# Loads with waits for landings between them, most of them as far as the third store of y, in a linear-attention, gated-MLP and channel-mix kernel

## Chip, cores and metric

The kernel runs on one NeuronCore of one Trainium2 chip. The metric is the device time of one execution in microseconds. Five engines work side by side: TensorE (PE), VectorE (DVE), ScalarE (ACT), GpSimd (POOL) and SyncE (SP). In this kernel nearly all DMAs are issued by SP, in the order of its program.

## The reference

For two batches, eight heads, 768 tokens and head size 48 it computes a linear attention with a decaying state, then a gated MLP with a spatial gate, then a channel mix:

```python
for t in range(S):                       # attention, per batch and head
    cur = einsum('bhd,bhe->bhde', u[None] * kt, vt)
    y[:, :, t] = einsum('bhd,bhde->bhe', rt, state + cur)
    state = wt[:, :, :, None] * state + einsum('bhd,bhe->bhde', kt, vt)
# x = y by token [2, 768, 384]; gated MLP with w_in [384, 1024], w_sg [768, 768], w_out [512, 384]
h = gelu(x @ w_in); u, v = h[..., :512], h[..., 512:]
v_s = einsum('ts,bsd->btd', w_sg, layernorm(v) * g_ln) + b_sg[None, :, None]
x = x + (u * v_s) @ w_out
# channel mix with w_k [384, 1024], w_v [1024, 384], w_r [384, 384]
xk, xr = mu_k * x + (1 - mu_k) * x_prev, mu_r * x + (1 - mu_r) * x_prev
return sigmoid(xr @ w_r) * (relu(xk @ w_k) ** 2 @ w_v)
```

All inputs and the output are float32.

## The kernel before

**Stages.** The attention runs over NP = 8 pairs of heads. A pair goes through six levels (0 to 5), on which parts of the score matrix of doubled size are made, and then through its states and outputs. The work is laid out in 22 numbered slots. In slot s the pair q is at level s - 2q, so up to three pairs are in work at once, and a new pair begins every two slots (a slot pair). The lists `pe_jobs` and `act_jobs` give the order of TensorE's and ScalarE's work in each slot; VectorE follows `pe_jobs`. From slot 16 on groups of the gated MLP for batch 0 ("V", "U") are mixed in; after slot 21 the rest of the MLP and the channel mix follow as dense matmuls (lines 1287 to 1289).

**A slot on each engine.** TensorE transposes w, k and r of the next pair (`turn_job`, L1201), makes the scores of a level (`level_job`, L1277, with a few matmuls on ones before it, L1256), transposes kT (job "kt", L1206), makes the increments of the states (`u_job`, L1224, needs v), the outputs (`yl_job` L1235, `y_job` L1248), and transposes a row tile of w_sg (job "sg", L1211) in slots 7, 9, 11, 13, 14 and 15. ScalarE copies what is transposed (L683 to L698), copies y (`copy_y`, L732) and lays out the rows of a pair three or four slots before their transposes (`lay_rows`, L824: job "row"). VectorE scales k and r for the next level (L929, L936) and takes the scores under a mask (L955, at level 0 L947). kt of pair q stands in slot 2q + 6, where a slot pair is counted from below.

**Weight halves.** Matmuls of the MLP use each weight as a high part (fp32r) and a low part. ScalarE makes the high part (`high_half`, L836), VectorE the low part (`low_half`, L982, waits for the high one). `HIGH_SLOTS` and `LOW_SLOTS` say in which slot each piece is done; ("inv", m) is one half (512 columns) of row tile m of w_in. ScalarE does its pieces where the job "high" stands in the slot, VectorE at the end of the slot. Both wait for the load, `win_in[m]`.

**SP's program.** `load_pair(q)` issues three DMAs of 288 KB (w, k and r of a pair) into one of three raw buffers, and waits beforehand until the buffer's former pair has been laid out (`rows_laid`; `second_rows` for pair 4). `load_v(q)` issues four DMAs of 72 KB each into one of four vt buffers, after that buffer is zeroed by POOL (q < 4) or pair q - 4 is done (`mixed`). `load_sg(t)` brings 384 KB of w_sg into a ring of three, `load_win(m)` 512 KB of w_in. `store_y(q)` waits until y of pair q is copied and writes it to xT in two or three DMAs; `copy_y(q)` on ScalarE waits until y of pair q - 1 has been stored. After the loads of the start SP runs `for q in range(NP)`: store_y(q), load_v(q + 4), load_sg(3 + q) while q < 3, and `load_last_of_mlp()` (parameters and w_out) at q = 3. SP waits for no landing there, except through these semaphores. Its queue of issued DMAs is served by 16 DMA engines, which bring the engines' instructions as well.

## Time and profile before

| | us |
|---|---|
| median of 3 runs | 377.81 |
| lowest and highest of the 3 | 375.28, 378.95 |
| the profiled execution | 378.42 |
| its span, first to last instruction | 376.7 |
| TensorE matmul busy | 359.4 (95% of the span) |
| TensorE weight load busy | 334.9 (89%) |
| VectorE busy | 236.2 (63%) |
| ScalarE busy | 180.3 (48%) |
| GpSimd busy | 73.8 (20%) |
| mean granted TensorE clock | 0.982 of full |

The profile is one execution. Times in its rows are microseconds from the start of the span. A row of the timeline is one instruction or a merged run of them; what stands in brackets is how long the engine was idle before, and who ended that; "issue" means that the engine waited for nothing that the profile shows. Busy times of pipelined matmuls are modelled at their ends. DMAs appear on SP's timeline at their issue, and "us to landing" is from the issue to the last byte's signal.

### The profile page before, as it was taken

What the parts mean: (1) busy time and instruction counts of PE and PEld (TensorE: products, weight loads), DVE (VectorE), ACT (ScalarE), POOL (GpSimd) and SP (SyncE); (2) the same over time, 40 slices, a digit from 0 to 9 for tenths busy, and PEclk for the clock granted to TensorE, in tenths of its full rate; (3) what the DMA queues carried; (4) which work ended last, traced back from release to release, by engine and by line L of the source; (5) the groups of instructions that cost most, each with busy time, mean ns of one, the idle gap of its engine ahead of it and who ended that gap; (6) DMA issues with size and microseconds to landing.
All of it is one profiled execution on the core that took longest, in us unless ns stands there. A gap on an engine that the chain in (4) does not pass through costs nothing.

```text
span 376.7 us, 11220 instructions
## 1 busy us (share of the span) xinstructions
PE 359.4 (95%) x4909; PEld 334.9 (89%) x4909; DVE 236.2 (63%) x399; ACT 180.3 (48%) x310; POOL 73.8 (20%) x113
## 2 busy tenths in 40 slices
PE   8888898999988999999999999999999999999996
PEld 6766787888866889999899999999999999999996
DVE  5887578688886688675453679788953116752111
ACT  3755367577575457611240681388738003753000
POOL 6860102102000000000000026039600001851000
PEclk9998599999999999999999999999999999999999
DMA  7699704224340110200000040050000111000011
GB/s 237 221 266 274 187 3 108 53 60 111 66 117 6 34 25 11 75 2 0 0 2 0 2 167 3 14 217 2 0 2 0 44 42 42 2 0 2 21 58 48
DMA packets 27776, 23.73 MB, mean 63 GB/s; under 512 B 15696, under 2 KB 25296, under 8 KB 27728
## 3 DMA queue, kind: packets, MB, share of 16 engines
q1 hardware_dynamic: 27312, 23.02, 21.4%
q8 instruction: 39, 0.64, 0.7%
q14 instruction: 9, 0.07, 0.1%
q10 hardware_dynamic: 416, 0.00, 0.1%
HBM read 18.29 MB, written 2.36 MB: 55 GB/s over the span
## 4 chain that ended last, share of the span: by engine, by line
PE 89%; issue 4%; ACT 3%; DVE 2%; DMA 1%; ACTq 0%; POOL 0%; DVEq 0%; POOLq 0%
PE ps L1287 22%; PE ps L1289 21%; PE ps L1288 21%; PE ps L1277 9%; PE ps L1201 5%; PE ps L1224 3%; PE ps L1248 2%; PE ps L1206 2%; PE ps L1235 2%; DMA ucol<-in_u_dram 1%; PE ps L1211 1%; PE ps L1256 1%; ACT yT L732 1%; ACT tok_k L824 1%; ACT kU L684 0%
## 5 line engine op out<-in xcount | busy, mean ns | idle before, releaser
L660 POOL TENSOR_TENSOR sq_f<-sq_f 128x384 f32<-128x384 f32 x32 | 33.8, 1071 | 74.9 <-ACT sq_f L802 74.8
L1277 PEld LDWEIGHTS ps<-r,kT 48*64 48x64 f32 x1920 | 33.0, 137 | 11.8 <-issue 9.1
L1277 PE MATMUL ps<-r,kT 48*64 48x32 f32 x1920 | 37.4, 222 | 3.9 <-issue 3.7
L1096 DVE TENSOR_TENSOR ot<-ps,ee 128x384 f32<-128x384 f32 x12 | 6.7, 557 | 54.6 <-PE ps L1289 54.6
L1081 DVE TENSOR_TENSOR sq_l<-sq_f,sq_h 128x384 fp32r<-128x384 f32 x32 | 27.7, 864 | 10.4 <-ACT sq_h L807 10.4
L1288 PE MATMUL ps<-xk_l,wk_h 128*128 128x384 f32 x96 | 32.2, 335 | 0.0
L1289 PE MATMUL ps<-xk_h,wk_l 128*128 128x384 f32 x96 | 32.2, 335 | 0.0
L1287 PE MATMUL ps<-xk_h,wk_h 128*128 128x384 f32 x96 | 32.2, 335 | 0.0
L1289 PE MATMUL ps<-wv_h,sq_l 128*128 128x384 f32 x96 | 32.1, 334 | 0.0
L1287 PE MATMUL ps<-wv_h,sq_h 128*128 128x384 f32 x96 | 32.1, 334 | 0.0
L1288 PE MATMUL ps<-wv_l,sq_h 128*128 128x384 f32 x96 | 32.1, 334 | 0.0
L1288 PE MATMUL ps<-wsg_l,vn_h 128*128 128x384 f32 x96 | 32.1, 334 | 0.0
L1289 PE MATMUL ps<-wsg_h,vn_l 128*128 128x384 f32 x96 | 32.1, 334 | 0.0
L1287 PE MATMUL ps<-wsg_h,vn_h 128*128 128x384 f32 x96 | 32.1, 334 | 0.0
L929 DVE TENSOR_TENSOR kT<-kT,wb 112x384 f32<-112x384 f32 x40 | 22.4, 560 | 13.5 <-PE ps L1277 13.4
L955 DVE COPY_PREDICATED aT<-mask,ps 128x384 f32<-128x384 int8 x40 | 26.5, 663 | 0.0
L779 ACT CAST g_h<-uT 128x384 fp32r<-128x384 f32 x16 | 8.2, 514 | 32.9 <-DVE uT L1048 32.9
L936 DVE TENSOR_TENSOR r<-r,wb 112x384 f32<-112x384 f32 x40 | 22.2, 555 | 0.0
L655 POOL TENSOR_TENSOR wk_l<-wk_raw,wk_h 128x1024 fp32r<-128x1024 f32 x3 | 8.2, 2776 | 67.3 <-ACT wk_h L880 67.3
L807 ACT CAST sq_h<-sq_f 128x384 fp32r<-128x384 f32 x32 | 16.3, 509 | 6.6 <-POOL sq_f L660 6.3
L612 POOL TENSOR_TENSOR wb<-wb 112x192 f32<-112x192 f32 (+3 forms) x32 | 11.8, 378 | 37.8 <-DVE r L936 37.5
L1287 PEld LDWEIGHTS ps<-wv_h,sq_h 128*128 128x128 f32 x96 | 18.0, 188 | 0.0
(158 smaller groups left out, 905.9 us busy)
## 6 DMA issues: line engine op xcount, KB each, us to landing
vt<-in_v_dram SPq DMA_DIRECT2D x32, 72.0 KB, 4.3
sgn<-in_moe_w_sg_dram SPq DMA_DIRECT2D x6, 384.0 KB, 4.8
out_dram<-ot SPq DMA_DIRECT2D x12, 192.0 KB, 1.9
raw_w<-in_w_dram SPq DMA_DIRECT2D x7, 288.0 KB, 6.1
raw_k<-in_k_dram SPq DMA_DIRECT2D x7, 288.0 KB, 5.8
raw_r<-in_r_dram SPq DMA_DIRECT2D x7, 288.0 KB, 6.2
xT<-yT SPq DMA_DIRECT2D x12, 144.0 KB
win_raw<-in_moe_w_in_dram SPq DMA_DIRECT2D x3, 512.0 KB, 7.3
```

Of the source, the lines that this page charges most:

```text
L612: nc.gpsimd.tensor_tensor(blocks(q, 2 * h), pair_of(h, 0, q), pair_of(h, 1, q), ALU.mult).then_inc(w_joined, 1)
L660: nc.gpsimd.tensor_tensor(t, t, t, ALU.mult).then_inc(k_sq, 1)
L807: nc.scalar.copy(sq_h[:, f, c], sq_f[:, f, c]).then_inc(k_high, 1)
L929: nc.vector.tensor_tensor(t, t, pair_of(h, 1, q).unsqueeze(2).broadcast_to([ROWS, S // (2 * h), h]), ALU.mult).then_inc(k_scaled, 1)
L936: nc.vector.tensor_tensor(t, t, pair_of(h, 0, q).unsqueeze(2).broadcast_to([ROWS, S // (2 * h), h]), ALU.mult).then_inc(r_scaled_dve, 1)
L955: ins = nc.vector.copy_predicated(right(aT[q % 4][:, :, :, :].rearrange("p x c t -> p (x c t)"), h), mask[:, l - 1, 0:CH // 2].unsqueeze(1 ...
L1081: nc.vector.tensor_tensor(sq_l[:, f, c], sq_f[:, f, c], sq_h[:, f, c].bitcast(F32), ALU.subtract).then_inc(k_low, 1)
L1201: ins = nc.tensor.transpose(six_apart(dst[0:ROWS], c), tok[q % TOKS][kind][:, c, 0:ROWS], ident[:, :])
L1277: ins = nc.tensor.matmul(to[CHUNK[g], (x * C + c) * cols:(x * C + c + 1) * cols], kU[lo:hi, s] if l == 0 else kT[q % 4][lo:hi, s], rU[lo:h ...
L1287: nc.tensor.matmul(acc, ah, bh, start=(i == 0), stop=False)
L1288: nc.tensor.matmul(acc, ah, bl, start=False, stop=False)
L1289: ins = nc.tensor.matmul(acc, al, bh, start=False, stop=(i == n - 1))
```

## The change

Two things are changed.

1. SP's program. The helpers return the semaphore and value that tell of their last DMA's landing, and `landed(...)` makes SP wait for it before it goes on. Loads that were issued back to back at the start now follow one another, most of them after such a wait. sgn 1 and 2, v 2 and 3, win 1 and 2 move from before the first store of y to behind it; the later loads stand between the stores as far as store_y(4), where v 7 comes last. Each `load_v` from 4 on still waits for `mixed`, and stands one store later than before.
2. The high and low parts of w_in's pieces 0 and 1: ScalarE's from slots 4 and 5 to 6 and 11, VectorE's from slots 4 and 5 to 7 and 12.

No compute instruction and no DMA is added or taken away. The new waits are SP's alone.

```diff
-    HIGH_SLOTS = {("inv", 0): 4, ("inv", 1): 5, ("inv", 2): 13, ("inu", 0): 14, ("inu", 1): 15, ("inu", 2): 16,
+    HIGH_SLOTS = {("inv", 0): 6, ("inv", 1): 11, ("inv", 2): 13, ("inu", 0): 14, ("inu", 1): 15, ("inu", 2): 16,
...
-    LOW_SLOTS = {("inv", 0): 4, ("inv", 1): 5, ("inv", 2): 14, ("inu", 0): 16, ("inu", 1): 17, ("inu", 2): 17,
+    LOW_SLOTS = {("inv", 0): 7, ("inv", 1): 12, ("inv", 2): 14, ("inu", 0): 16, ("inu", 1): 17, ("inu", 2): 17,
...
             def load_pair(q):
...
+                return signal, 16 * ((q - 1) // RAWS + 1)
             def load_v(q):
...
+                return v_in[q % 4], 64 * (q // 4 + 1)
             def load_sg(t):
...
+                return sg_in[t], 16
             def load_win(m):
...
+                return win_in[m], 16
+
+            def landed(load):
+
+                sp.wait_ge(*load)
...
             load_pair(0)
             load_pair(1)
-            load_pair(2)
-            load_pair(3)
+            landed(load_pair(2))
+            landed(load_pair(3))
+            landed(load_v(0))
+            landed(load_pair(4))
             load_win(0)
-            load_v(0)
-            load_win(1)
-            load_pair(4)
-            load_sg(0)
-            load_v(1)
-            load_pair(5)
+            landed(load_sg(0))
+            landed(load_v(1))
+            landed(load_pair(5))
+            landed(load_pair(6))
+            landed(load_pair(7))
+            store_y(0)
             load_sg(1)
+            landed(load_v(2))
+            load_sg(2)
+            landed(load_v(3))
+            landed(load_win(1))
+            store_y(1)
             load_win(2)
-            load_v(2)
-            load_pair(6)
-            load_sg(2)
-            load_v(3)
-            load_pair(7)
-            for q in range(NP):
+            landed(load_sg(3))
+            load_sg(4)
+            landed(load_v(4))
+            store_y(2)
+            load_sg(5)
+            landed(load_v(5))
+            store_y(3)
+            load_v(6)
+            load_last_of_mlp()
+            store_y(4)
+            load_v(7)
+            for q in range(5, NP):
                 store_y(q)
-                if q + 4 < NP:
-                    load_v(q + 4)
-                if q < RING:
-                    load_sg(RING + q)
-                if q == RING:
-                    load_last_of_mlp()
```

## Rows read from the trace of the kernel before

**Rows 1.** The page, part 2 (TensorE's granted clock) and part 4 (chain).

```profile
PEclk9998599999999999999999999999999999999999
...
PE 89%; issue 4%; ACT 3%; DVE 2%; DMA 1%; ACTq 0%; POOL 0%; DVEq 0%; POOLq 0%
```

**Rows 2.** Table by stretches: start:end, length; engines' busy (x instructions); clock, DMA share, GB/s.

```profile
27.00:30.40 3.40, 3.40 (x60) 2.66 (x62) 2.28 (x4) 0.39 (x2) 0.51 (x1) 0.50 1.10 286
...
37.20:47.40 10.20, 9.05 (x135) 7.71 (x137) 5.54 (x10) 3.39 (x6) 1.85 (x4) 0.50 0.73 187
...
55.72:70.49 14.77, 12.93 (x436) 11.04 (x436) 11.24 (x21) 9.91 (x17) 2.44 (x6) 1.00 0.30 71
70.49:83.77 13.28, 12.94 (x436) 11.05 (x437) 11.25 (x21) 9.89 (x17) 2.43 (x6) 1.00 0.34 78
```

**Rows 3.** Timeline of TensorE: start, us, line, what, xcount, [idle before <-releaser].

```profile
25.89 0.82 PE L1277 MATMUL ps<-r,kT 48*64 48x32 f32 x41 [1.13 <-issue]
...
34.11 0.39 PE L1256 MATMUL ps<-ones 128*128 128x512 bf16 x1 [0.79 <-DVE aT L955]
...
35.50 0.30 PE L1277 MATMUL ps<-r,kT 48*64 48x32 f32 x3 [0.17 <-DVE aT L955]
36.24 0.89 PE L1277 MATMUL ps<-r,kT 48*64 48x32 f32 x45 [0.44 <-issue]
37.07 1.30 PE L1206 MATMUL ps<-ident,kT 112*128 112x112 f32 x6
...
43.25 1.11 PE L1277 MATMUL ps<-rU,kU 48*64 48x64 f32 x27 [1.15 <-issue]
...
55.72 0.79 PE L1206 MATMUL ps<-ident,kT 112*128 112x112 f32 x6 [0.23 <-ACT yT L732]
...
65.61 0.45 PE L1235 MATMUL ps<-aT,vt 64*48 64x64 f32 x14 [1.58 <-issue]
```

**Rows 4.** The page, part 3: the DMA queue of instructions: packets, MB, share.

```profile
q8 instruction: 39, 0.64, 0.7%
```

**Rows 5.** DMA queues from 62.2 to 63.2, then from 63.2 to 64.2.

```profile
q1 hardware_dynamic: 81, 0.20, 51.2%
...
q8 instruction: 1, 0.02, 5.8%
```

**Rows 6.** Timeline of SP's DMA issues.

```profile
5.40 0.66 SPq L505 DMA_DIRECT2D raw_r<-in_r_dram  x1
...
59.99 0.61 SPq L528 DMA_DIRECT2D sgn<-in_moe_w_sg_dram  x1
70.47 1.84 SPq L523 DMA_DIRECT2D xT<-yT  x3
```

**Rows 7.** Timeline of VectorE in slots 4, 5 and 8.

```profile
31.93 0.69 DVE L982 TENSOR_TENSOR win_l<-win_raw,win_h 128x512 fp32r<-128x512 f32 x1 [0.76 <-ACT win_h L836]
...
37.54 0.72 DVE L982 TENSOR_TENSOR win_l<-win_raw,win_h 128x512 fp32r<-128x512 f32 x1
...
55.58 0.56 DVE L929 TENSOR_TENSOR kT<-kT,wb 112x384 f32<-112x384 f32 x1 [1.20 <-PE ps L1277]
```

**Rows 8.** Timeline of VectorE, then of TensorE, in slot 13.

```profile
92.35 0.56 DVE L936 TENSOR_TENSOR r<-r,wb 112x384 f32<-112x384 f32 x1
...
92.90 0.90 PE L1277 MATMUL ps<-r,kT 48*64 48x32 f32 x48
```

**Rows 9.** The page, part 6: DMA issues, count, KB each, median us to landing.

```profile
vt<-in_v_dram SPq DMA_DIRECT2D x32, 72.0 KB, 4.3
sgn<-in_moe_w_sg_dram SPq DMA_DIRECT2D x6, 384.0 KB, 4.8
...
raw_r<-in_r_dram SPq DMA_DIRECT2D x7, 288.0 KB, 6.2
...
tok_k<-in_k_dram SPq DMA_DIRECT2D x1, 288.0 KB, 2.9
```

**Rows 10.** Timeline of ScalarE in slot 4: the first rows of pair 4.

```profile
31.78 0.69 ACT L824 COPY tok_w<-raw_w 128x576 f32<-128x576 f32 x1
```

More of the change, by code:

```diff
@@ L502, in load_pair @@
                 for kind, src in (("w", w), ("k", k), ("r", r)) if q else (("k", k), ("r", r), ("w", w)):
-                    to, landed = (raw[(q - 1) % RAWS][kind][:, :], raw_in[(q - 1) % RAWS][kind]) if q else (
+                    to, signal = (raw[(q - 1) % RAWS][kind][:, :], raw_in[(q - 1) % RAWS][kind]) if q else (
                         flat(tok[0][kind])[:, 0:2 * C * D], tok_in[kind])
                     sp.dma_start(to.rearrange("p (x n) -> p x n", x=2),
-                                 src[b, 2 * p:2 * p + 2].rearrange("x (p c) d -> p x (c d)", p=P)).then_inc(landed, 16)
+                                 src[b, 2 * p:2 * p + 2].rearrange("x (p c) d -> p x (c d)", p=P)).then_inc(signal, 16)
+                return signal, 16 * ((q - 1) // RAWS + 1)
             def load_v(q):
```

## The prediction

> **What bounds the kernel now.** I read the page first. Part 4 (the chain that ended last) gives TensorE 89% of the span and "issue" 4%; part 2 shows its granted clock below 0.9 only in slices 4 and 5, of 9.4 us each [rows 1]. So from about 50 us on the kernel is bound by matmuls, and the change does not touch them. The loads, and the two weight halves that move, lie before 112 us. I therefore split the first 100 us with the table by stretches, where the DMA share stands near 1 before 30 and at 0.3 from 56 on [rows 2], and asked the timeline of TensorE for the idle times [rows 3].
>
> The transposes of kT (L1206) mark the start of each slot pair. That of pair 0 starts at 37.07 and that of pair 1 at 55.72: 18.65 us for slots 6 and 7 [rows 3]. The same work takes 14.77 us in slots 8 and 9 and 13.28 in slots 10 and 11, with the same 436 matmuls in both [rows 2]. Slots 8 and 9 hold one stall of 1.58 us put down to "issue" [rows 3], which is about their difference. Slots 6 and 7 lose 18.65 - 13.28 = 5.4 us: 1.15 in a stall of that kind at 43.25 [rows 3], and the other 4.2 because TensorE was granted 1.2 GHz instead of 2.4 GHz from 37.2 to 47.4 [rows 2]. Before the clock fell at 37.2, TensorE had stood idle 0.79, 0.17 and 0.44 us within 3 us: twice for a masked copy of VectorE, once for "issue". Before the fall at 27.0 it had stood idle 1.13 us, for "issue" [rows 3]. This is the price to look at: two short low stretches, the larger worth 4.2 us.
>
> What is "issue"? TensorE's program comes by DMA: the page counts 39 packets of kind instruction on q8 [rows 4]. The stall of 1.58 us ends at 65.61. From 62.2 to 63.2 the data queue q1 takes 51% of the DMA engines, with the sgn load issued at 59.99, and no instruction packet starts; in the next microsecond, where q1 is all but empty, one does [rows 5, 6]. So a fetch seems to be held until the large load ahead of it is done, and TensorE runs dry. The stalls at 25.89, 36.24 and 43.25 [rows 3] also lie where SP had two to four loads outstanding. I read it as likely, not proven.
>
> **The change, part by part.** The sum is made against the profiled execution: 378.42 us, with a span of 376.7. It is 0.6 above the median of 377.81; the three runs differ by 3.7 us, about the size of the larger low stretch.
>
> *Weight halves out of slots 4 and 5.* L982 for win 0 runs at 31.93 after 0.76 us of waiting for ScalarE's L836; the one for win 1 takes 0.72 at 37.54 [rows 7]. Around both VectorE is otherwise continuous, and TensorE waits 0.79 + 0.17 us for its masked copies right behind the first [rows 3]. Without the first, VectorE could go on about 1.1 us sooner (0.76 wait, 0.69 work, less what L1277's end allows), so TensorE gets back those waits: **-0.95 us**. The second lies beside TensorE work in slot 6: nothing more. Bounds: 0 to -2.2 (0.76 + 0.69 + 0.72).
>
> *Where the halves go.* ScalarE's (about 0.6 us each) fall in slots 6 and 11, VectorE's in 7 and 12. At the end of slot 7 VectorE is idle 1.20 us before 55.58 [rows 7], which hides 0.65 us; if TensorE comes faster there, that cover shrinks, and the price is at most 0.7. At the end of slot 12 there is no cover: VectorE is continuous, its L936 ends at 92.35 + 0.56 = 92.91, and TensorE's level starts at 92.90, just in time [rows 8]. What is pushed in before it delays that: **+0.6 us** (bounds 0 and 0.7).
>
> *The clock.* If the 0.79 + 0.17 us of idle time are gone ahead of 37.2 and the fetch in slot 5 meets only load_v(1) (288 KB in small pieces) instead of load_pair(6) and sgn, the clock should hold: **-4.2 us**. Bounds: 0 (it falls anyway, a little later) and -4.2 - 1.7 (half of the 3.4 us at 27.0 too [rows 2]).
>
> *Loads spaced in slots 0 to 6.* SP now waits for landings. The raw_r of pair 2 is issued at 5.40 and takes about 6.2 us [rows 6, 9], so the wait ends near 11.6. From there each step costs its issues plus the last landing. A 288 KB load with little ahead of it landed in 2.9 us, a vt quarter in 4.3 (median), sgn in 4.8 [rows 9]. My estimates from these: pair 3 landed at 16.5, v 0 at 22, pair 4 at 26.5, win 0 and sgn 0 at 32, v 1 at 37, pairs 5, 6 and 7 at 42, 47 and 51.5. Pair 4's rows are first needed at 31.78 [rows 10], and its w lands near 24.5. So nothing is late, and store_y(0), behind all of it on SP, is not due before y is copied near 55.7, at the end of slot 7. The stalls of 1.13, 0.44 and 1.15 us [rows 3] sum to 2.7. At most one group of loads is outstanding now, but one nearly always is. I take half: **-1.35 us** (bounds 0 and -2.7).
>
> *Loads moved behind the stores.* sgn 1 and 2, win 1 and 2, v 2 and v 3 now lie after 55.7, beside sgn 3 to 5, v 4 and v 5, which were there already. Behind SP's waits in that stretch stand store_y(1) and store_y(2): by the same steps (v 2 landed at 63, v 3 at 69, win 1 at 73) store_y(1) goes out near 73 instead of 70.47 [rows 6]. Who waits for it is L732 of the pair after, one slot pair later: hidden. But large loads in this stretch rise from three to seven. Of the three, one made a stall of 1.58 us [rows 3]. Four more at a third of that each: **+2.1 us** (bounds 0 and 4 x 1.58 = 6.3). What covers the others is only that no fetch happens to fall behind them.
>
> Here a rule of the Trainium skill speaks against the whole of it. The page DMA: Bandwidth & Descriptors, section Queues, rings and completion order, says that each DMA engine goes round between the queue rows it has work for, packet by packet. By that, an instruction packet waits for one data packet, however many loads stand in q1, and both fetch terms (-1.35 and +2.1) are nil; the sum would be -4.55 instead of -3.8. The trace disagrees at one place at least: no instruction packet started while q1 was busy before 63.2 [rows 5].
>
> Sum: -0.95 + 0.6 - 4.2 - 1.35 + 2.1 = -3.8 us. From the profiled 378.42 that is 374.6, from the median 374.0. I forecast **374.3 us**.
>
> **The rivals.**
>
> 1. *The clock falls anyway* (0.23). A fetch stall ahead of the same stretch is enough: 1.13 us was before 27.0. The 4.2 us are then not won: -0.95 + 0.6 - 1.35 + 2.1 = +0.4, 378.2 to 378.8 us. For it: one or other of the stalls stays, since a load is nearly always outstanding. Against it: stretches with 1.58 us idle in slots 8 and 9 kept the full clock [rows 2, 3].
>
> 2. *The loads do not hold the fetches* (0.15). TensorE's "issue" is then its own matter, and the spacing changes nothing that waits; what remains is the moved halves, -0.95 + 0.6, with or without the clock: 373.6 or 377.7 us, about as likely. For it: load_v(5) and sgn 4 were in flight in slots 10 and 11 without a stall [rows 2]. This is also what the page's rule would give.
>
> 3. *Slower: stalls in slots 8 to 11* (0.10). Loads of sgn and win come one upon another from 57 to 92, and fetches fall behind them. Each caught one costs 1.58 us; with four more than now and the clock not gained, -0.95 + 0.6 - 1.35 + 6.3 = +4.6, some 382.7 us. It decides from the fourth caught fetch on; up to two, the forecast stands. Against it: each landing waited for leaves the queue empty a while, and two of three escaped before.
>
> 4. *Both low stretches and nearly all early stalls go* (0.11): -0.95 + 0.6 - 4.2 - 1.7 - 2.7 + 1.0 (two late catches of a third each) = -7.95, 369.9 to 370.5 us.
>
> The forecast has the remaining 0.41, with its own range of 371.5 to 376.5. A load that lands too late (pair 4 has the smallest margin, about 7 us) I count within rival 3.
>
> **How the numbers follow.** A measurement of this kernel can tell about 1% from no change: under 374.0 is faster, over 381.6 slower. The forecast lies just on that line, so a bit under half of its chance counts as faster (0.18), with rival 4 (0.11), half of rival 2 (0.07) and some of rival 1's scatter (0.02): 0.38. Slower has rival 3, 0.10. The rest, 0.52, is within 1%. The range has to take in rival 1 and most of the spread to rival 4: 371.0 to 379.2, leaving out rival 3 and the better half of rival 4.
>
> **What the profile after would show.** Right: no low clock between 37 and 47; slots 6 and 7 in 13.3 to 14.8 us; TensorE's waits for L955 in slots 4 and 5 gone; L982 of win 1 ahead of slot 13's first level, and that level about 0.6 us late; fewer "issue" stalls before 50 us, one to three between 57 and 92. Wrong: the clock low for 7 to 10 us somewhere before 50; "issue" stalls where no large load is outstanding; L824 waiting for a landing of raw, which would say that the spacing is too wide; or a sum of "issue" in slots 8 to 11 over 5 us.

## The result, and the profile after

| us | before | after |
|---|---|---|
| median of 20 executions each, taken in turns | 378.10 | 380.03 |
| lowest and highest of the 20 | 373.31, 384.54 | 375.58, 385.50 |
| the profiled execution | 378.42 | 379.80 |
| mean over the 152 executions of the kernel before that ran beside the experiments, and over all 40 of the kernel after | 379.15 | 380.47 |

The ratio is 1.0063 with a 95% interval of 1.0036 to 1.009. The change costs 0.6%: within the 1% that I called no change, but on the other side of it from the forecast, and above the range's 379.2. The ratio leaves out the executions that lie far above a kernel's fastest; here these are the ones with more time at the low clock, which turns out to be part of the matter, so for the experiments I give the mean difference over all executions too.

The page of the kernel after. Part 2 answers to [rows 1], the queues to [rows 4]:

```profile
PEclk9999999899978999999999999999999999999999
...
q1 hardware_dynamic: 27312, 23.02, 21.0%
q8 instruction: 39, 0.64, 0.7%
...
PE 87%; issue 5%; POOL 2%; ACT 2%; DMA 1%; DVE 1%; ACTq 0%; DVEq 0%; POOLq 0%
```

The dip in the clock has left slices 4 and 5 and stands in slices 8, 12 and 13. The traces give the low stretches themselves: 3.4 us at 27.0 and 10.2 us at 37.2 before, and 3.4 us at 71.4, 6.8 at 102.2 and 3.4 at 115.8 after. Both sum to 13.6 us. "issue" is 5% of the chain and was 4%.

The table by stretches of the kernel after, cut at the kT transposes (L1221, which was L1206) as [rows 2] is. Columns: stretch, us, busy us and count of PE, PEld, DVE, ACT and POOL, granted clock, DMA share, GB/s.

```profile
0.00:49.11 49.11, 41.76 (x1195) 34.49 (x1203) 40.45 (x77) 29.47 (x54) 23.90 (x54) 1.00 0.55 161
...
33.77:49.11 15.34, 13.28 (x439) 11.40 (x436) 12.10 (x23) 9.13 (x16) 2.43 (x6) 1.00 0.50 135
49.11:63.31 14.20, 12.77 (x435) 11.04 (x437) 11.26 (x21) 9.91 (x17) 2.44 (x6) 1.00 0.63 171
63.31:79.46 16.15, 14.38 (x436) 12.53 (x437) 11.44 (x21) 10.40 (x18) 2.44 (x6) 0.89 0.50 146
79.46:94.05 14.59, 13.00 (x436) 11.22 (x437) 11.69 (x21) 9.18 (x15) 2.60 (x7) 1.00 0.40 92
...
49.11:129.56 80.45, 71.69 (x2079) 61.48 (x2083) 58.89 (x106) 46.84 (x72) 8.51 (x22) 0.92 0.42 106
```

Slots 6 and 7 take 15.34 us instead of 18.65, at the full clock, and kT of pair 1 starts at 49.11 instead of 55.72: 6.6 us are won by there. Then slots 10 and 11 take 16.15 instead of 13.28 and slots 12 and 13 14.59 instead of 13.28. From kT of pair 1 to kT of pair 6 the kernel before takes 72.53 us (55.72 to 128.25), the kernel after 80.45. All that was won is lost there, and 1.3 us more. The loss has two parts: 3.6 us up to kT of pair 4 (44.94 us instead of 41.33), and 4.3 us from there to kT of pair 6 (94.05 to 129.56, 35.51 us, instead of 97.05 to 128.25, 31.20 us). After kT of pair 6 both take the same 248.4 us.

The timeline of TensorE after, which answers to [rows 3]; start, duration, and in brackets the idle time before with its releaser:

```profile
33.77 0.79 PE L1221 MATMUL ps<-ident,kT 112*128 112x112 f32 x6
...
49.11 0.80 PE L1221 MATMUL ps<-ident,kT 112*128 112x112 f32 x6 [0.23 <-ACT yT L747]
...
58.42 0.45 PE L1250 MATMUL ps<-aT,vt 64*48 64x64 f32 x14 [1.01 <-issue]
...
71.33 0.78 PE L1292 MATMUL ps<-r,kT 48*64 48x32 f32 x18 [1.38 <-issue]
...
88.78 0.33 PE L1250 MATMUL ps<-aT,vt 64*48 64x64 f32 x5 [0.91 <-issue]
...
93.46 0.65 PE L1292 MATMUL ps<-r,kT 48*64 48x32 f32 x27 [0.50 <-issue]
...
101.62 0.30 PE L1292 MATMUL ps<-r,kT 48*64 48x32 f32 x3 [1.46 <-issue]
...
110.16 0.79 PE L1221 MATMUL ps<-ident,kT 112*128 112x112 f32 x6 [0.23 <-ACT yT L747]
```

The idle times put down to "issue" between 50 and 98 us sum to 4.28 us, where the kernel before has 1.95. Two idle times stand right before a fall of the clock, the second behind that stretch: 1.38 us idle until 71.33, low from 71.4; 1.46 us until 101.62, low from 102.2. The third fall, at 115.8, follows 1.85 us idle until 114.75; the kernel before stood idle 1.57 us until 115.03 at the same place in its program, and kept the full clock.

SP's timeline shows what was in flight for the one at 71.33; an issue's duration is the second column:

```profile
66.10 0.33 SPq L534 DMA_DIRECT2D win_raw<-in_moe_w_in_dram  x1
69.67 1.84 SPq L525 DMA_DIRECT2D xT<-yT  x3
71.55 0.58 SPq L534 DMA_DIRECT2D win_raw<-in_moe_w_in_dram  x1
```

And the DMA view of the microsecond 67.8 to 68.8, then of 68.8 to 69.8 (queue and kind: packets, MB, share of 16 engines):

```profile
q1 hardware_dynamic: 90, 0.34, 85.4%
...
q8 instruction: 1, 0.02, 5.9%
q1 hardware_dynamic: 9, 0.00, 2.1%
```

This is the pattern of [rows 5] once more: while win 1 (512 KB, moved into this stretch by the change) fills q1, no instruction packet starts; it does in the microsecond in which q1 is empty, and TensorE goes on at 71.33. The trace's packet record has this one at 69.16, so that is 2.2 us after its start. By the rule of the Trainium skill that the prediction weighed (DMA: Bandwidth & Descriptors, Queues, rings and completion order) a packet would wait for one data packet only; this trace does not agree here either.

### The profile page after: what moved, and what is told of

Its sections match the earlier page's. It is cut to its first block, busy times and chain, and to the rows that moved or that the text cites. A ratio compares the mean times of both kernels' runs of the same rounds, so it can differ in the third digit from the quotient of the medians.

```text
span 378.0 us, 11219 instructions
## 1 busy us (share of the span) xinstructions
PE 358.3 (95%) x4897; PEld 335.7 (89%) x4909; DVE 237.5 (63%) x399; ACT 180.2 (48%) x310; POOL 74.5 (20%) x113
## 3 DMA queue, kind: packets, MB, share of 16 engines
HBM read 18.29 MB, written 2.36 MB: 55 GB/s over the span
## 4 chain that ended last, share of the span: by engine, by line
PE 87%; issue 5%; POOL 2%; ACT 2%; DMA 1%; DVE 1%; ACTq 0%; DVEq 0%; POOLq 0%
PE ps L1302 22%; PE ps L1304 22%; PE ps L1303 21%; PE ps L1292 9%; PE ps L1216 3%; PE ps L1239 2%; PE ps L1250 2%; PE ps L1263 2%; PE ps L1221 2%; POOL wb L627 1%; PE ps L1226 1%; DMA ucol<-in_u_dram 1%; POOL vt L663 1%; ACT yT L747 1%; PE ps L1271 1%
## 5 line engine op out<-in xcount | busy, mean ns | idle before, releaser
L1292 PEld LDWEIGHTS ps<-r,kT 48*64 48x64 f32 x1920 | 33.4, 137 | 13.7 <-issue 11.9
L944 DVE TENSOR_TENSOR kT<-kT,wb 112x384 f32<-112x384 f32 x40 | 23.4, 584 | 19.3 <-PE ps L1292 19.3
L951 DVE TENSOR_TENSOR r<-r,wb 112x384 f32<-112x384 f32 x40 | 23.0, 575 | 0.0
L822 ACT CAST sq_h<-sq_f 128x384 fp32r<-128x384 f32 x32 | 16.3, 510 | 6.6 <-POOL sq_f L675 6.2
```

The source lines that it names most:

```text
L822: nc.scalar.copy(sq_h[:, f, c], sq_f[:, f, c]).then_inc(k_high, 1)
L944: nc.vector.tensor_tensor(t, t, pair_of(h, 1, q).unsqueeze(2).broadcast_to([ROWS, S // (2 * h), h]), ALU.mult).then_inc(k_scaled, 1)
L951: nc.vector.tensor_tensor(t, t, pair_of(h, 0, q).unsqueeze(2).broadcast_to([ROWS, S // (2 * h), h]), ALU.mult).then_inc(r_scaled_dve, 1)
L1292: ins = nc.tensor.matmul(to[CHUNK[g], (x * C + c) * cols:(x * C + c + 1) * cols], kU[lo:hi, s] if l == 0 else kT[q % 4][lo:hi, s], rU[lo:h ...
```

## The experiments

Each experiment ran on one chip beside executions of the kernel before, in part the same ones for several experiments. For each I give the mean difference to those over all executions with its 95% interval, the ratio, and from the profile where the time lies: "late stalls" are the idle times of TensorE put down to "issue" between 50 and 98 us (before: 1.95; in kernels with a weight half in slot 12 up to 0.6 us of it comes from that half, as the first experiment shows), "pairs 1 to 6" is the time between their kT transposes (before: 72.53, after: 80.45), with "pairs 1 to 4" (41.33, 44.94) and "pairs 4 to 6" (31.20, 35.51) as its parts. "Low clock" is, for each execution, 2 x (1 - mean granted clock) x its time, in us: the time spent at 1.2 GHz instead of 2.4; as a mean over executions it is 18.1 (+-1.2) for the kernel before and 18.0 (+-2.5) after.

Two questions are asked. Is it the size of the loads in slots 8 to 13 that costs (fetches held behind them), or the new order of SP (v one store later, its waits, the parameters)? And is the time at the low clock changed, moved, or a matter of the single execution?

**One part alone: the halves.** The kernel before with the two lines of slots only.

```diff
-    HIGH_SLOTS = {("inv", 0): 4, ("inv", 1): 5, ...
+    HIGH_SLOTS = {("inv", 0): 6, ("inv", 1): 11, ...
-    LOW_SLOTS = {("inv", 0): 4, ("inv", 1): 5, ...
+    LOW_SLOTS = {("inv", 0): 7, ("inv", 1): 12, ...
```

> SP's program of before; only the high and low parts of w_in's pieces 0 and 1 move (ScalarE to slots 6 and 11, VectorE to 7 and 12). Theory F (instruction fetches are held behind large loads, TensorE runs dry, and the idle time brings its clock down): the loss of the changed kernel comes from the loads, so this one is at or a little under before: -0.95 + 0.6 us, a ratio of 0.995 to 1.001, with the stalls put down to issue as before (25.9, 36.2, 43.3, 65.6). Rival H (the halves at slots 7 and 12 carry the loss): slower by 1 to 2.4 us, a ratio of 1.003 to 1.007.

Measured: -0.76 us (+-2.08), ratio 1.0014 (0.9968 to 1.006). At slot 13, where I feared 0.6 us:

```profile
88.63 0.90 PE L1277 MATMUL ps<-r,kT 48*64 48x32 f32 x48
```

The level begins 9.41 us after the slot pair's kT at 79.22; before it was 92.90 - 83.77 = 9.13 [rows 8]. That is 0.3 us, but not all: slots 12 and 13 together take 13.86 us (79.22 to 93.08) instead of 13.28 (83.77 to 97.05), since the transposes of w_sg behind the level are late as well. VectorE and TensorE there, in the kernel before and then here:

```profile
93.28 0.56 DVE L920 TENSOR_TENSOR r<-ps,wT 112x384 f32<-112x384 f32 x1
93.94 0.85 PE L1211 MATMUL ps<-ident,sgn 128*128 128x128 f32 x6
```

```profile
89.32 0.55 DVE L920 TENSOR_TENSOR r<-ps,wT 112x384 f32<-112x384 f32 x1
89.97 0.84 PE L1211 MATMUL ps<-ident,sgn 128*128 128x128 f32 x6 [0.44 <-issue]
```

In both, the transposes start 0.10 us after this instruction of VectorE ends, and the half has pushed it back by 0.6 us; the profile puts TensorE's idle time down to "issue". The six other profiles with the half in slot 12 and no large stall near it show the same 13.87 us, and the second profile of the kernel before 13.28. So the half costs the 0.6 us that I feared. Over the executions the halves can't be told from nothing, and the clock still fell in this profile, for 3.4 us at 26.2 and 6.8 at 36.5: moving them does not hold it.

**The late loads of w_sg made small.** The kernel after; w_sg's tiles 1 to 5 bring 16 KB instead of 384 (the MLP then works with a wrong w_sg).

```diff
-    sp.dma_start(sgn[:, t % RING, :], w_sg[t * P:(t + 1) * P, :])...
+    sp.dma_start(sgn[:, 1, 32 * t:32 * t + 32], w_sg[t * P:(t + 1) * P, 0:32])...   # t >= 1
```

> The changed kernel, but the row tiles 1 to 5 of w_sg are not loaded: 16 KB each is, and TensorE transposes tile 0 in their place. Same instructions on all engines, 1.84 MB less in the queue between 53 and 92 us. Theory F: the stalls near 58, 71 and 89 us (1.01, 1.38, 0.91 us) go, and with the one at 71 the low clock behind it (1.7 us): 3 to 5 us faster than the changed kernel, 1 to 3 us under before, a ratio to before of 0.992 to 0.997. Rival R (a fetch waits for one data packet at most, so stalls are TensorE's own): stalls of the same number and size, time as the changed kernel, 1.004 to 1.009.

Measured: -2.24 us (+-1.78), ratio 0.9983 (0.9942 to 1.0023), low clock 10.8 us. Late stalls 3.49; the largest, 1.69 us until 73.43, now stands behind win 1, which is still whole. The mean lies where held fetches say, 1 to 3 us under before; the ratio does not (expected 0.992 to 0.997), and the largest stall was expected to go. Pairs 4 to 6 still take 35.31 us here, as in the kernel after.

**Without the waits.** The kernel after, in which `landed` waits for nothing.

```diff
-                sp.wait_ge(*load)
+                return load
```

> The changed kernel with its order of loads, but SP waits for no landing. Theory F: the loads of slots 0 to 6 pile up again, early stalls of some 2 to 3 us and a low clock before 50 us come back, while the late part keeps its seven large loads: slower than the changed kernel by 1 to 4 us, a ratio to before of 1.008 to 1.017. Rival R: no change against the changed kernel, 1.004 to 1.009.

Measured: +1.78 us (+-1.85), ratio 1.0099 (1.0055 to 1.0143). Late stalls 5.69, the largest 2.23 us until 75.91; early ones (12 to 50 us) 2.93, and the clock was low for 6.8 us from 36.2, as expected. This is the highest ratio of all, but its interval overlaps that of the kernel after: taking the waits out gains nothing, so they are not what costs. Whether they help is not shown.

**The same loads small in the kernel before** (w_sg's tiles 3 to 5, those that follow a store).

```diff
-    sp.dma_start(sgn[:, t % RING, :], w_sg[t * P:(t + 1) * P, :])...
+    w_ = S if t < 3 else 32
+    sp.dma_start(sgn[:, t % RING, 0:w_], w_sg[t * P:(t + 1) * P, 0:w_])...
```

> The kernel before, but of row tiles 3 to 5 of w_sg only 32 columns are loaded (16 KB each). Three large loads fewer between 60 and 93 us. Theory F: the stall of 1.58 us at 65.6 goes, nothing before 60 changes: 1 to 2 us faster than before, ratio 0.995 to 0.998. Rival R: the stall stays and the ratio is 0.998 to 1.002.

Measured: -2.78 us (+-1.88), ratio 0.9989 (0.9937 to 1.0041). The stall of 1.58 us before 65.61 [rows 3] is gone and late stalls are 1.0 us. That proves little: the stall is missing as well from the second profile of the kernel before and from the one with the halves alone, where the sgn loads are whole, and the ratio missed what was expected (0.995 to 0.998). What speaks for a held fetch is the packet itself: it started 7.5 us behind kT of pair 1 in the first profile (63.21, kT at 55.72) and 5.4 us behind it in the second (59.18, kT at 53.79), where nothing stalled.

**v one store earlier.** The kernel after with v 4 behind store_y(1), v 5 behind store_y(2), v 6 before store_y(3), v 7 behind it: the rival that the order of v costs.

```diff
             store_y(1)
-            load_win(2)
+            load_v(4)
             landed(load_sg(3))
+            load_win(2)
             load_sg(4)
-            landed(load_v(4))
             store_y(2)
-            load_sg(5)
-            landed(load_v(5))
-            store_y(3)
+            load_v(5)
+            landed(load_sg(5))
             load_v(6)
+            store_y(3)
+            load_v(7)
             load_last_of_mlp()
             store_y(4)
-            load_v(7)
```

> The changed kernel with v 4 to v 7 one store earlier, where the kernel before has them (v 7 behind store_y(3), v 6 ahead of it); all waits up to store_y(1) as they are. It tests where the loss of slots 14 to 17 comes from (kt of pair 4 to kt of pair 6 takes 35.5 us in the changed kernel, 31.2 before). Theory V (v 7 issued at 111, into the first dense group, and v 6 beside parameters and w_out at 95 to 104 hold the fetches there and let the clock fall at 102 and 116): that stretch goes back to 31 to 32 us, 3 to 4 us faster than the changed kernel, ratio to before 0.994 to 0.999. Rival P (the parameters' small packets and w_out do it, which stand where they stood): the stall of about 1.5 us near 101.6 stays, the stretch takes 34 to 36 us and the ratio 1.003 to 1.008.

Measured: +0.36 us (+-1.86), ratio 1.0039 (0.9985 to 1.0093). Late stalls 5.96, and TensorE stood idle longer than anywhere else. SP's timeline of this kernel, then TensorE's:

```profile
81.37 0.33 SPq L534 DMA_DIRECT2D win_raw<-in_moe_w_in_dram  x1
81.75 0.43 SPq L530 DMA_DIRECT2D sgn<-in_moe_w_sg_dram  x1
...
84.11 2.74 SPq L517 DMA_DIRECT2D vt<-in_v_dram  x4
86.90 1.18 SPq L530 DMA_DIRECT2D sgn<-in_moe_w_sg_dram  x1
```

```profile
89.11 0.33 PE L1250 MATMUL ps<-aT,vt 64*48 64x64 f32 x5 [3.49 <-issue]
```

The instruction packet ahead of this stall started at 86.26, behind win 2, sgn 4, store_y(2) and most of v 5, and before sgn 5 was issued. Right after the stall, from 90.2 on, the clock was low for 13.7 us. So the new order brought large loads together at another place, and the test is not clean: pairs 4 to 6 take 33.66 us (after 35.51, before 31.20), of which 7.5 us are still at the low clock. That v's place costs is neither shown nor ruled out by it.

**The same, with the parameters and w_out later** (behind store_y(4) and store_y(5)): the rival that these cost.

```diff
             load_v(7)
-            load_last_of_mlp()
             store_y(4)
+            load_last_of_mlp()
             for q in range(5, NP):
                 store_y(q)
+                if q == 5:
+                    load_wout()
```

> As the run before (v 4 to v 7 one store earlier), and the parameters behind store_y(4), w_out behind store_y(5), in the stretch of dense matmuls. Theory V: no further gain in kt of pair 4 to kt of pair 6, 31 to 32 us, ratio 0.993 to 0.999. Rival P: only this one loses the stall near 101 to 104; the stretch falls to 31 us, ratio 0.992 to 0.998, and it is 2 us or more under the run before.

Measured: +0.42 us (+-2.25), ratio 1.0008 (0.9958 to 1.0057). The stall of 1.46 us near 102 is still there, as 1.18 us until 105.64, but the clock did not fall behind it, and pairs 4 to 6 take 30.77 us, as in the kernel before. The time did not follow: late stalls are 5.64 us, and the clock was low for 10.2 us from 32.6. Neither rival is confirmed over the executions.

**Both kernels again**, unchanged, as a measure of how much one profile can say.

> The changed kernel once more, for a second profile. Theory F with chance (where a fetch meets a load, and when the low clock falls, differ between executions): early gain again (kt of pair 1 at 49 to 52 us), late loss again (kt of pair 1 to kt of pair 4 43 us or more, against 39.8 for three times 13.28), but the low stretches at other places. Rival (fixed places): the low stretches again at 71, 102 and 116.

> The kernel before once more, for a second profile. Theory F: kt of pair 1 at 53 to 56 us with one or two low stretches before 50, kt of pair 1 to kt of pair 4 in 40 to 42 us, kt of pair 4 to pair 6 in 30 to 32. If kt of pair 1 comes at 50 or sooner here, the early gain was one execution's luck.

Measured: after +1.71 us (+-3.53), ratio 0.9966 (0.989 to 1.0042); before -2.79 us (+-2.33), ratio 0.9938 (0.988 to 0.9996), which is the same kernel on both sides, eight executions against 35: intervals of so few executions can miss. The pattern in the trace repeats all the same. Stretches to kT of pair 1 and from there to pair 6, kernel before again:

```profile
0.00:53.79 53.79, 45.38 (x1195) 37.48 (x1203) 40.14 (x78) 30.09 (x55) 23.84 (x54) 0.90 0.71 208
53.79:125.17 71.38, 65.78 (x2078) 56.27 (x2083) 58.00 (x105) 46.46 (x71) 8.51 (x22) 1.00 0.31 73
```

and kernel after again, the second stretch:

```profile
49.52:131.55 82.03, 74.67 (x2078) 64.03 (x2083) 58.75 (x106) 46.85 (x72) 8.50 (x22) 0.88 0.41 104
```

Late stalls are 1.43 us before and 4.44 after. Pairs 4 to 6 take 31.20 us before, to the hundredth as in the first profile, and 38.57 after. The clock fell in the kernel after at 101.0, with another stall of 1.46 us until 101.02: 8.0 us behind kT of pair 4, where it was 8.1 in the first profile, and 8.1 with the small w_sg. That fall is no matter of chance places.

**The kernel before with one large load more behind each of the first three stores** (w_in's tile 2, brought again into its own place).

```diff
             for q in range(NP):
                 store_y(q)
+                if q < 3:
+                    sp.wait_ge(win_in[2], 16 * (q + 1))
+                    load_win(2)
```

> The kernel before, but SP loads the 512 KB of w_in's tile 2 three times more, one each behind store_y(0), store_y(1) and store_y(2) (56 to 90 us); ScalarE reads it in slot 13 as before. Nothing else changes and no engine waits for the copies sooner. Theory F (large loads in slots 8 to 13 hold instruction fetches): stalls put down to issue between 50 and 98 us rise from 1 to 2 us to 4 us or more, kt of pair 1 to kt of pair 4 from 40 to 41.3 to 43 us or more, ratio 1.004 to 1.012. Rival R (stalls are TensorE's own, or only SP's waits matter): stalls and stretch as before, ratio 0.998 to 1.002.

Measured: +0.79 us (+-2.69), ratio 1.0042 (0.9978 to 1.0106). Late stalls 1.9 us, as before, where 4 us or more were expected: three large loads more, added to the kernel before, brought no more stalls in this profile. Pairs 1 to 4 take 43.42 us instead of 41.33 and 40.18, with a low stretch of 3.4 us behind a stall of 1.14 us until 81.87. As a test of what a large load costs, it is a miss for held fetches in the stalls and inconclusive in the time. This profile also has the longest low stretch of all, 30.7 us from 28.2 on, which lies ahead of the first store and so ahead of anything this edit adds.

**Early loads spaced, late ones as before.** After's waits up to pair 7, but sgn 1, sgn 2, win 1, v 2 and v 3 packed between them, win 2 last, and then the stores with v 4 to 7 and sgn 3 to 5 as in the kernel before.

```diff
-            landed(load_v(0))
+            load_v(0)
...
-            landed(load_sg(0))
+            load_sg(0)
             landed(load_v(1))
+            load_sg(1)
             landed(load_pair(5))
+            load_v(2)
             landed(load_pair(6))
+            load_sg(2)
+            landed(load_win(1))
+            load_v(3)
             landed(load_pair(7))
+            load_win(2)
             store_y(0)
+            load_v(4)
+            load_sg(3)
+            store_y(1)
...
```

> The halves moved as in the change; waits for landings only ahead of store_y(0), with sgn 1 and 2, v 2 and 3, win 1 and 2 back there, stacked two or three to a wait; behind store_y(0) the order of before (v, then sgn), no waits. Theory F: it keeps most of the early gain (kt of pair 1 at 49 to 52.5 us against 53.8 to 55.7) and the late part of before (kt of pair 1 to pair 4 in 40 to 42 us, pair 4 to pair 6 in 30 to 32): 2 to 4 us faster than before, ratio 0.989 to 0.995. If instead the early gain came from there being fewer loads in slots 0 to 7 at all, kt of pair 1 comes at 53 or later and the ratio is 0.997 to 1.003.

Measured: +0.08 us (+-1.84), ratio 1.0017 (0.9974 to 1.0059). Late stalls went down to 2.36 us, but store_y(0) came too late. SP's timeline and then TensorE's:

```profile
61.90 1.22 SPq L525 DMA_DIRECT2D xT<-yT  x2
```

```profile
67.92 1.38 PE L1221 MATMUL ps<-ident,kT 112*128 112x112 f32 x6 [4.20 <-ACT yT L747]
```

ScalarE's copy of the next pair (L747) waits for the store, and TensorE's kT for ScalarE: 4.20 us, and a low stretch of 10.2 us from 66.4 on. Pairs 4 to 6 take 30.35 us. The wait may have taken what the late loads gave back; the next order but one asks that.

**Late loads tiny.** The kernel after with small w_sg as above, v from 2 on as one of its chunks, and win 1 and 2 moved ahead of pair 3's landing (so that MLP and attention compute with wrong data).

```diff
+            load_win(1)
+            load_win(2)
             landed(load_pair(3))
...
-            landed(load_win(1))
             store_y(1)
-            load_win(2)
```

> The changed kernel with its early waits, but hardly any data behind store_y(0): w_in's tiles 1 and 2 are loaded ahead of the first wait, of w_sg's tiles 1 to 5 only 16 KB each (TensorE transposes tile 0 instead), of v 2 to 7 only one chunk in six. Parameters and w_out stay. Theory F: no fetch is held between 55 and 98 us; kt of pair 1 to kt of pair 4 takes 40 to 41 us (3 x 13.28 and up to 0.6 for the half in slot 12) against 43.5 to 45 in the changed kernel, kt of pair 4 to pair 6 30 to 32; ratio to before 0.980 to 0.990, which is the price of all late holding. Rival W (the loss comes with the new program itself: the halves in slots 11 and 12, or the place of instructions): 43 us or more there, ratio over 1.000.

> The changed kernel with hardly any data behind store_y(0), once more (w_in's tiles 1 and 2 ahead of the first wait, 16 KB each of w_sg's tiles 1 to 5, one chunk in six of v 2 to 7). Theory F (late loads hold fetches): the mean time with low clock taken out is 1 us or more under that of the changed kernel run beside it. Rival W (the loss is not the late loads): within 0.5 us of it.

Measured: +1.37 us (+-3.75) and +0.90 us (+-3.41), six executions each, medians 379.72 and 379.76: the expectation was missed twice, although late stalls were only 1.7 and 2.66 us. The second profile shows one reason:

```profile
63.07 1.51 PE L1230 MATMUL ps<-ident,sgn 128*128 128x128 f32 x6 [2.46 <-DMA sgn<-in_moe_w_sg_dram]
```

Another megabyte at the start pushed SP's whole chain back: store_y(0) went out at 58.99 and sgn 1 at 60.25, TensorE waited 2.46 us for it, and in this profile the clock was low for 13.7 us from 60.8 on. The edit changed two things at once. It does not account for the miss: the first profile has neither the wait nor a stall over 1.84 us, and its 372.4 us are the fastest of six executions whose median is 379.72. The last experiment asks the same with win 1 and 2 left in their place.

**The order mended.** From the one above (early spaced, late as before), with v 3 and pair 7 behind store_y(0), win 2 behind store_y(1), and one wait, for v 5.

```diff
             landed(load_win(1))
+            store_y(0)
             load_v(3)
             landed(load_pair(7))
-            load_win(2)
-            store_y(0)
             load_v(4)
             load_sg(3)
             store_y(1)
-            load_v(5)
+            load_win(2)
+            landed(load_v(5))
```

> As the kernel with early waits and the late order of before (e10), whose store_y(0) went out at 61.9 us behind the landings of pair 7 and let ScalarE wait 4.2 us: now store_y(0) stands ahead of v 3 and pair 7, and w_in's tile 2 behind store_y(1). Theory F: the 4.2 us go; kt of pair 1 at 49 to 52, pair 1 to pair 4 in 41 to 43 us, pair 4 to pair 6 in 30 to 32; ratio 0.990 to 0.998. If bytes in flight simply move their price from the early to the late stretch, 43 to 45 us there and a ratio of 0.998 to 1.006.

> The mended order (e12) once more: early waits, store_y(0) in time, late part in the order of before without waits. If its gain is real: ratio 0.992 to 0.998 again and a mean 1 to 3 us under before on the same chip. If it was chance: ratio 0.998 to 1.004.

Measured: -1.67 us (+-2.31), ratio 0.9953 (0.9904 to 1.0001), and -3.23 us (+-2.33), ratio 0.9978 (0.9931 to 1.0025); the mean of the two is -2.45 us (+-1.6), with a low clock of 8.7 us (+-2.9) against 18.1. Both ratios' intervals reach 1. Its second profile:

```profile
0.00:48.28 48.28, 42.81 (x1203) 34.14 (x1203) 40.31 (x77) 29.53 (x54) 23.92 (x54) 1.00 0.63 177
48.28:126.61 78.33, 70.75 (x2083) 60.38 (x2083) 58.57 (x106) 46.98 (x72) 8.52 (x22) 0.93 0.40 100
```

This is the version that beats both in the mean: the early gain stays, and pairs 1 to 6 take 78.33 us (77.13 in the first profile) instead of 80.45. The gain on the kernel after does not lie in slots 8 to 13: pairs 1 to 4 take 46.41 and 47.85 us (after 44.94, 43.46 and 51.64), more than was expected, and late stalls are 4.50 and 3.71 us. It lies behind kT of pair 4, where pairs 4 to 6 take 30.72 and 30.48 us at the full clock.

**The kernel after, a third time.**

> The changed kernel a third time. If the loss of 0.6% is real: mean 0.5 to 3 us over before on the same chip, low stretches of 15 to 20 us a run as before has, and 0.8 to 1.8 us more with them taken out. If it was chance: within 0.5 us with them taken out.

Measured: +3.25 us (+-2.31), ratio 1.0057 (1.0017 to 1.0096). kT of pair 1 at 49.61, pairs 1 to 6 in 86.60 us (4 to 6 in 34.96), late stalls 5.27 (one of 2.09 us until 60.68, one of 1.66 until 93.80, each right before a low stretch: 6.8 us from 60.4, 13.7 from 94.6).

**More matmuls on ones in the kernel before**, ahead of the levels: the rival that the clock falls for want of such filling, whatever the loads.

```diff
-            **{(q, 1): 2 for q in range(3, NP)}}
+            **{(q, 1): 3 for q in range(3, NP)}, **{(q, l): 1 for q in range(2, NP) for l in (3, 5)}}
```

> The kernel before with 17 more matmuls on ones (one more at level 1 of pairs 3 to 7, one each at levels 3 and 5 of pairs 2 to 7), about 0.22 us each, 3.7 us in all if nothing hides them. Theory C (low stretches begin where TensorE is idle among small matmuls, and its idle time there is what decides): low stretches fall from 18 us to under 9 us a run, worth about 3.4 us, so the mean stays within 1.5 us of before, and its spread shrinks. Rival: low stretches stay at 15 to 20 us and the time rises by 2 to 4 us.

Measured: +1.56 us (+-1.82), ratio 1.004 (1.0009 to 1.0072); low clock 14.3 us against 16.3 of the kernel before beside it, where under 9 were expected. If the clock gains at all, the added work costs more.

**Small w_sg and v, everything else as after.** SP's program, its waits and its order are exactly the kernel after's; only w_sg's tiles from 1 on are 16 KB and v from 2 on is one chunk (wrong data for MLP and attention).

```diff
+                n_ = C if q < 2 else 1
-                        sp.dma_start(vt[q % 4][CHUNK[g], g, :, 64 * x:64 * x + D], ...
+                        sp.dma_start(vt[q % 4][CHUNK[g], g, 0:n_, 64 * x:64 * x + D], ...
```

> The changed kernel with SP's program exactly as it is, but of w_sg's tiles 1 to 5 only 16 KB each are loaded (TensorE transposes tile 0 instead) and of v 2 to 7 only one chunk in six; win 1 and 2, parameters and w_out stay whole. Theory F (late loads hold instruction fetches, stalls and low clock follow): stalls put down to issue between 50 and 98 us under 3 us (changed kernel 4.3 to 5.3), kt of pair 1 to kt of pair 6 in 71 to 77 us (80.5 to 86.6), mean time 2 to 5 us under the changed kernel's 380, that is 375 to 378. Rival W (something else of the new program): stalls over 4 us, mean 379 to 382.

Measured: -5.75 us (+-2.42), ratio 0.9898 (0.9844 to 0.9953), low clock 6.0 us (+-4.3) against 20.0 of the kernel before beside it; six executions. The two stretches of its profile:

```profile
0.00:49.89 49.89, 45.88 (x1204) 37.10 (x1204) 40.64 (x77) 29.56 (x54) 24.10 (x54) 0.93 0.56 161
49.89:124.97 75.08, 67.45 (x2083) 57.26 (x2083) 58.84 (x106) 46.87 (x72) 8.50 (x22) 0.98 0.26 67
```

The early gain is there as in the kernel after, the DMA share behind it is 0.26 instead of 0.42, and the stretch takes 75.08 us instead of 80.45; pairs 4 to 6 take 31.21 us, as in the kernel before. So the bytes that are in flight from 50 us on cost time in this order. Three things limit what it proves. It takes away bytes that the kernel before loads late as well (sgn 3 to 5, v 4 to 7), so its 5.75 us are more than the price of the change. SP's waits end sooner when the loads are small, so order and waits are not tested apart from the bytes. And the kernels with tiny late loads, which differ from it only by win 1 and 2 at the start, stand at +1.16 us (+-2.4) over twelve executions; this contradiction is not resolved.

**Over all of them.** TensorE's instruction packets come at every 256th of its instructions. In 18 profiles (all but that with more matmuls on ones) I took each packet between 12 and 98 us and counted how many instructions TensorE had begun when it started, less 256 for each packet before it; a gap is the time between the starts of two of TensorE's instructions. With 0 to 60 KB landed on q1 in the 2 us before, a packet (84 of them) came 260 instructions in, and 1% were followed by a gap of 0.9 us or more; with 60 to 200 KB (46) 282 and 7%; with 200 to 400 KB (85) 283 and 25%; over 400 KB (129) 332 and 34%. A fetch comes later the more data lands ahead of it, and one in three of those behind a full queue is followed by such a gap. Counted by idle time of the matmuls alone the shares are 1, 2, 15 and 29%. This goes over all profiles at once, and it is the firmest support here for held fetches.

## Why the prediction was wrong, step by step

**The early half stood.** kT of pair 1 came 6.6 us sooner, 49.11 (and 49.52, 49.61) against 55.72; the terms that lie there, -0.95 - 4.2 - 1.35, gave 6.5. A fit to 0.1 us is luck: over the seven profiles with this early part kT of pair 1 comes at 49.98 in the mean, over four with that of before at 55.90, so 5.9 us are won. The landings came as estimated: pair 3 waited for until 16.2 (estimate 16.5), v 0 until 22.2 (22), pair 4 until 26.9 (26.5), win 0 and sgn 0 until 31.6 (32), v 1 until 36.8 (37), pairs 5 to 7 until 42.6, 48.0 and 52.7 (42, 47, 51.5). Nothing was late. store_y(1) went out at 69.67, not 73. Early stalls (12 to 50 us) are 3.66 and 4.21 us in the two profiles before and 2.74, 2.22 and 1.96 in the three after: -1.6 in the mean, where I had -1.35.

**Two steps failed together: "The clock", -4.2 us, taken as won, and "Loads moved behind the stores", +2.1 us, which counted the idle time of late stalls and nothing that comes with them.** I sized the second at one stall in three of 1.58 us for four more loads. In the three profiles of the kernel after, late stalls are 4.28, 4.44 and 5.27 us against 1.95 and 1.43: +3.0 in the mean, instead of +2.1. That alone would not have turned the sign. The step left out the falls of the clock behind late stalls, and it looked only as far as 92 us. A straight line through the 152 executions of the kernel before gives 0.37 us of time for each us at the low clock, and with that the stretch from pair 1 to 6 can be added up for every profile:

| profile | pairs 1 to 6, us, against 72.53 | of it pairs 4 to 6, against 31.20 | late stalls, against 1.95 | low clock in it, us x 0.37 | the last two together |
|---|---|---|---|---|---|
| after | +7.9 | +4.3 | +2.3 | 13.6: +5.0 | +7.3 |
| after again | +9.5 | +7.4 | +2.5 | 20.5: +7.6 | +10.1 |
| after, third | +14.1 | +3.8 | +3.3 | 23.9: +8.8 | +12.1 |
| mended, first | +4.6 | -0.5 | +2.6 | 3.4: +1.3 | +3.9 |
| mended, second | +5.8 | -0.7 | +1.8 | 10.2: +3.8 | +5.6 |
| small w_sg and v | +2.6 | 0.0 | +0.7 | 3.4: +1.3 | +2.0 |
| before again | -1.2 | 0.0 | -0.5 | 0 | -0.5 |

The sums of the last column follow the measured stretch to 2 us; they are estimates, and a line through whole executions need not hold in one stretch. The column of pairs 4 to 6 is what the prediction has nothing for: about half of the loss (4.3 of 7.9, 7.4 of 9.5, 3.8 of 14.1) lies where v 6, v 7, the parameters and w_out are in flight, and in every order with v 4 to 7 one store earlier (the mended one, the one before it, and that with the parameters later) these pairs take 30.4 to 30.8 us. The one exception is the kernel with v alone one store earlier, which came to pair 4 with its clock low. So the place of v remains a rival for this part, as do the bytes (31.21 us with small ones); each figure is of one profile, and no run here separates the two.

**The clock term was taken from one execution as if it were won.** Where I looked it was won in part: no low stretch of more than 3.4 us stood before 50 us in the three profiles after. But three kernels with the same program up to there (small w_sg, small w_sg and v, parameters later) fell for 6.8, 6.8 and 10.2 us between 32 and 45. And late falls came in: 13.6 to 23.9 us of low clock in pairs 1 to 6 of the three profiles after, at 60 to 122 us, none in the two before. Over the executions the time at the low clock is the same, 18.1 and 18.0 us; beside their own executions of the kernel before the last two groups after had even more, 19.8 against 18.5 and 20.2 against 16.3. On the mean the term is 0 where I had -4.2. The prediction listed under "wrong" a sum of stalls over 5 us in slots 8 to 11 and a clock low before 50 us; the first profile after showed neither (2.7 us of such stalls in slots 8 to 11), and the forecast still missed. It did not list a clock low after 50, since [rows 2] showed a stretch with 1.58 us idle at the full clock, one case out of one.

**The halves, -0.95 + 0.6.** Alone they gave -0.76 us (+-2.08) and a ratio of 1.0014, so their net of -0.35 can't be told from nothing. The +0.6 for slot 12 was right: slots 12 and 13 take 13.87 us with the half and 13.28 without. The -0.95 is not shown: TensorE's waits for L955 near 34 and 35 us are missing from the second profile of the kernel before too, with the halves in their old slots, and it stood idle there 1.43 us until 35.08 for "issue" instead; with the halves moved it stood idle 1.80 us until 35.51. In the kernel after VectorE's half runs in 0.68 us,

```profile
86.16 0.68 DVE L997 TENSOR_TENSOR win_l<-win_raw,win_h 128x512 fp32r<-128x512 f32 x1
```

ahead of the first level of slot 13, as forecast; the level's own lateness is covered there by a stall of 0.91 us until 88.78.

**The sum with the measured terms:** -0.35 (halves, within their interval) + 0 (clock) - 1.6 (early stalls) + 3.0 (late stalls) = +1.05 us. The means in the first table differ by +1.3 (+-1.2), and at 18 us of low clock the lines through time and low clock of the two kernels lie 1.3 us apart. That the sum comes so near is in part luck: the stalls are of two and three profiles.

**The rivals.** Rival 3 was nearest in kind, fetches caught behind sgn and win, and its condition "the clock not gained" held too; its +4.6 was too much, and a good part of the loss lies behind the slots 8 to 11 that it names. Rival 2, loads that hold no fetch, is unlikely: packets come later behind more data over 18 profiles, and the same order of DMAs with small loads gave -5.75 us; against that stand the two runs with tiny late loads and the reloaded win 2. Rival 1 was right that the clock falls anyway, mostly in another place; its 378.2 to 378.8 us lie inside the range. Rival 4 has no run that shows it; small late loads come nearest, with the early gain kept and 6.0 us at the low clock, at a median of 373.76 against its 369.9 to 370.5.

**What stays open.** Why the clock falls at some idle times of a given length and not at others: the traces show falls behind idle times of 0.6 us (until 32.84 with small w_sg and v, low from 34.7) to 3.5 us, while 2.03 us until 112.20 without the waits and 1.58 us until 65.61 before passed at the full clock. Why the kernels with tiny late loads and a crowded start were no faster: one of two profiles shows a wait of 2.46 us, the other (372.4 us) none of that size. And what costs in pairs 4 to 6, the place of v or the bytes.

## What to carry to other kernels

A load can have a price even when nobody waits for its data: the packets of TensorE's own program came later while data filled the queue, and TensorE ran dry behind some of them. Large loads moved out of a crowded start took that price with them to where they went; of the orders tried, the one that left part of them early and part behind the first stores had the best mean, though not clear of noise by its ratio. And a low stretch of the clock in one profiled execution is a draw, not a term: price it by the mean of the granted clock over many executions of both kernels, look whether falls come back at the same place of the program, and ask of each removed idle time whether the change makes another.

## What was new of the hardware

- The clock's low stretches differ from one execution to the next of the same kernel far more than the change's effect: 3.4 to 30.7 us long in the profiles. Most stand at other places each time, but not all: behind the same stall, 8.0 to 8.2 us behind kT of pair 4, the clock fell in two profiles of the kernel after and in the one with small w_sg. The executions of the kernel before spread over 372 to 387 us, and most of that goes with the low clock (correlation 0.86 over 152 executions): 0.37 us of time for each us, some 6.6 us in a run.
- SP's waits for landings cost nothing that showed as long as the stores of y behind them went out in time (taking them out gave no gain); the first store going out at 61.90 instead of close behind the copy cost 4.20 us at once.
